# Attention ahead of two multilayer perceptrons: loads held to two at a time, one mask product per head, 512-column idle products, and new orders of work

**Profile.** The page is one execution under the profiler, slowest core; times in us unless marked ns, Lnnn a source line. Parts: engine busy times, 40 slices in busy tenths (PEclk is TensorE's granted clock), DMA queues, the critical chain, the costliest instruction groups (busy, mean ns, idle before and its releaser), DMA issues.

```text
span 620.5 us, 11974 instructions
## 1 busy us (share of the span) xinstructions
PE 609.3 (98%) x4692; PEld 568.8 (92%) x4692; DVE 361.7 (58%) x798; ACT 222.1 (36%) x508; POOL 281.5 (45%) x232
## 2 busy tenths in 40 slices
PE   7889999999999999999999999999999999999998
PEld 6779999999999999989989989989989989989987
DVE  3567487757658597846446446446446456455452
ACT  2468563533443345432322322232232232232210
POOL 2668963352353388873353353353353353350300
PEclk9669999999999999999999999999999999999999
DMA  8741202120120110020030030030030030010012
GB/s 310 266 125 42 98 1 69 68 70 0 69 69 2 57 60 23 12 96 31 22 116 1 20 117 1 6 125 8 3 123 11 2 115 21 1 70 1 0 52 101
DMA packets 16807, 36.96 MB, mean 60 GB/s; under 512 B 2928, under 2 KB 3440, under 8 KB 16752
## 3 DMA queue, kind: packets, MB, share of 16 engines
q1 hardware_dynamic: 16608, 35.91, 17.0%
q10 hardware_dynamic: 144, 0.29, 0.1%
HBM read 33.84 MB, written 2.36 MB: 58 GB/s over the span
## 4 chain that ended last, share of the span: by engine, by line
PE 98%; issue 1%; DVE 0%
PE ps L1286 31%; PE ps L1288 31%; PE ps L1287 30%; PE ps L1275 2%; PE ps L1244 1%; PE ps L1233 1%; PE ps L1283 1%; PE ps L1218 1%; PE ps L1222 0%; DVE y L1031 0%; DVE ones L1035 0%
## 5 line engine op out<-in xcount | busy, mean ns | idle before, releaser
L1286 PE MATMUL ps<-xf_hi,wa_hi 128*128 128x288 f32 x672 | 200.0, 298 | 0.0
L1287 PE MATMUL ps<-xf_lo,wa_hi 128*128 128x288 f32 x672 | 198.9, 296 | 0.0
L1288 PE MATMUL ps<-xf_hi,wa_lo 128*128 128x288 f32 x672 | 198.2, 295 | 0.0
L502 POOL TENSOR_TENSOR wb_lo<-raw_b,wb_hi 128x512 fp32r<-128x512 f32 x48 | 61.1, 1306 | 181.1 <-ACT wb_hi L658 181.1
L1286 PEld LDWEIGHTS ps<-xf_hi,wa_hi 128*128 128x128 f32 x672 | 126.5, 188 | 0.8 <-ACT wa_hi L649 0.2
L1287 PEld LDWEIGHTS ps<-xf_lo,wa_hi 128*128 128x128 f32 x672 | 126.7, 189 | 0.5
L1288 PEld LDWEIGHTS ps<-xf_hi,wa_lo 128*128 128x128 f32 x672 | 127.0, 189 | 0.0
L1288 PE MATMUL ps<-wb_hi,h_lo 128*128 128x512 f32 (+1 forms) x292 | 113.0, 387 | 0.0
L1287 PE MATMUL ps<-wb_lo,h_hi 128*128 128x512 f32 (+1 forms) x292 | 113.0, 387 | 0.0
L1286 PE MATMUL ps<-wb_hi,h_hi 128*128 128x512 f32 (+1 forms) x292 | 112.8, 386 | 0.0
L1031 DVE SCALAR_TENSOR_TENSOR y<-ps,p_norm,y 128x512 f32<-128x512 f32 (+1 forms) x64 | 47.5, 743 | 103.0 <-PE ps L1288 103.0
(11 more groups left out here) (87 smaller groups left out, 787.2 us busy)
## 6 DMA issues: line engine op xcount, KB each, us to landing
raw_a<-in_wa SPq DMA_DIRECT2D x48, 256.0 KB, 3.5
raw_b<-in_wb SPq DMA_DIRECT2D x24, 512.0 KB, 4.1
q_buf<-in_q SPq DMA_DIRECT2D x8, 288.0 KB, 7.1
v_loc<-in_v_near SPq DMA_DIRECT2D x4, 512.0 KB, 5.0
result<-y SPq DMA_DIRECT2D x8, 256.0 KB, 2.0
k_buf<-in_k SPq DMA_DIRECT2D x7, 288.0 KB, 7.5
v_str<-in_v_far SPq DMA_DIRECT2D x4, 384.0 KB, 6.3
k_buf<-in_k ACTq DMA_DIRECT2D x1, 288.0 KB, 4.4
```

What stands on the lines that cost most here:

```text
L502: nc.gpsimd.tensor_tensor(wb_lo[:, :, cols], raw_b[:, :, cols], wb_hi[:, :, cols].bitcast(F32), ALU.subtract).then_inc(s_wb_lo, 1)
L1286: nc.tensor.matmul(dst, a_hi, b_hi, start=first, stop=False)
L1287: nc.tensor.matmul(dst, a_hi, b_lo, start=False, stop=False)
L1288: return nc.tensor.matmul(dst, a_lo, b_hi, start=False, stop=last)
```

**Old kernel.**

- time, median of 3 runs: 622.05 us (621.69 to 623.39)
- profiled execution, its own time: 622.3 us
- profiled execution, span: 620.5 us
- PE busy: 609.3 us (98% of the span)
- DVE, ACT, POOL busy: 361.7, 222.1, 281.5 us
- chain that ended last: PE 98%, issue 1%

**Computes.**

```python
# q, k, v: 2 x 8 heads x 576 x 64. Heads 0-3: mask_local; heads 4-7: mask_strided.
mask_local = (rel >= 0) & (rel < 32)
mask_strided = (rel >= 0) & (pos[None, :] % 32 == pos[:, None] % 32)
scores = np.where(masks, np.matmul(q, k.T) / sqrt(64), -1e9)
attn = np.exp(scores - max(scores))
x = (attn / (sum(attn) + 1e-09)) @ v              # reshaped to 1152 tokens x 512

h = np.maximum(x @ w_in, 0.0)                     # 512 x 2048
x = h * h @ w_out                                 # 2048 x 512

p = domain_probs / (domain_probs.sum(-1, keepdims=True) + 1e-09)
for e in range(4):                                # 512 x 1024, 1024 x 512
    out += p[:, e:e + 1] * (np.maximum(x @ w1[e], 0.0) @ w2[e])
```

**Change tried.** Ahead of and between the loads of the attention, the list of SyncE now waits for earlier loads to have landed, so that about two are under way at a time; the order of the loads is new, and the first weights come in parts. The mask of a local pair is written by one product per head, with a wider mask tile, in place of one product and a small one (`never`). The idle products have 512 columns and fp32r operands; eight run at the start in place of twelve of 128 columns in fp32, and eight more stand before the first transposes. The four sums of the first weights go from GpSimd to VectorE. The orders of all four lists in the attention and the first block are new. The lists of ScalarE and VectorE change on in the same manner behind what is shown, among `wb_high`, `h_high`, `x_high(1, ...)`, `third_sum`, `y_tile` and `h_low` of block 0.

```diff
...
-    LOCAL_CONSTANTS = 8
-    CONSTANTS = LOCAL_CONSTANTS + 5
+    LOCAL_CONSTANTS = 7
+    CONSTANTS = LOCAL_CONSTANTS + 2 + 5
...
         across = [at(f"across{i}", [P, P], at_masks + i * P * 4, F32R) for i in range(2)]
-        mask_local = at("mask_local", [P, KW], at_masks + 2 * P * 4, F32R)
-        mask_strided = at("mask_strided", [P, SW], at_masks + (2 * P + KW) * 4, F32R)
-        never = at("never", [P, STRIDE], at_masks + (2 * P + 2 * KW) * 4)
+        mask_local = at("mask_local", [P, LOCAL_GROUPS, KW], at_masks + 2 * P * 4, F32R)
+        at_more = at_masks + (2 * P + LOCAL_GROUPS * KW) * 4
+        mask_strided = at("mask_strided", [P, SW], at_more, F32R)
+        ones = at("ones", [P, P], at_more + KW * 4, F32R)
         v_loc = at("v_loc", [P, 2, 2, 8, DH], at_xf_lo + XF)
...
-        at_raw_prob = at_masks + (2 * P + 2 * KW + STRIDE) * 4
+        at_raw_prob = at_more + (KW + P) * 4
         raw_prob = at("raw_prob", [P, PROBS, 2, GROUPS, KW + 1], at_raw_prob)
...
         warm = little("warm", [P, 1])
-        ones = at("ones", [P, P], at_wb)
         smax = little("smax", [P, 2, 2, GROUPS])
...
+        LOW_ON_VECTOR = (T2,)
         BLOCKS1 = 2 * MOE1_SUBS
...
-            def load_a(s):
+            def load_a(s, parts=range(4)):
                 if s > 0:
...
                     sp.wait_ge(s_wa_lo, FORMS * s)
-                for i in range(4):
+                for i in parts:
                     sp.dma_start(raw_a[:, i, :, :], wa[s, :, i, :, :]).then_inc(s_raw_a, 16)
-            def load_b(s):
+            def load_b(s, parts=range(2)):
                 if s > 0:
...
                     sp.wait_ge(s_wb_lo, KT * s)
-                for i in range(2):
+                for i in parts:
                     sp.dma_start(raw_b[:, 2 * i:2 * i + 2, :], wb[s, :, 2 * i:2 * i + 2, :]).then_inc(s_raw_b, 16)
...
+            def landed_qk(n):
+                sp.wait_ge(s_q_in[n % QK_BUFS], 16 * (n // QK_BUFS + 1))
+                sp.wait_ge(s_k_in[n % QK_BUFS], 16 * (n // QK_BUFS + 1))
+            def landed_v(n):
+                b, pair = divmod(n, PAIRS)
+                sp.wait_ge(s_v_in[pair], (32 if is_local(n) else 16) * (b + 1))
+            def landed_a(parts):
+                sp.wait_ge(s_raw_a, 16 * parts)
             load_qk(0)
             load_qk(1)
+            landed_qk(0)
             load_qk(2)
+            landed_qk(1)
+            load_a(0, (0, 1))
+            landed_qk(2)
             load_v(0)
+            load_a(0, (2, 3))
+            landed_v(0)
             load_qk(3)
-            load_a(0)
+            landed_a(4)
+            load_v(1)
+            landed_qk(3)
             load_qk(4)
-            load_v(1)
+            landed_v(1)
+            load_v(2)
+            landed_qk(4)
             load_qk(5)
-            load_v(2)
+            landed_v(2)
+            load_v(3)
+            load_shares()
+            landed_qk(5)
             load_qk(6)
-            load_v(3)
+            landed_v(3)
+            load_v(4)
+            landed_qk(6)
             load_qk(7)
-            load_v(4)
+            landed_v(4)
             load_v(5)
-            load_b(0)
+            landed_qk(7)
+            load_v(6)
+            landed_v(5)
             load_v(7)
-            load_shares()
-            load_v(6)
+            landed_v(6)
+            load_b(0, (0,))
+            landed_v(7)
+            load_b(0, (1,))
             for s in range(1, SUBS):
...
             across_blocks(across[0], 4)
-            done(nc.gpsimd.memset(mask_local[:, :].bitcast(F32), 0.0))
-            done(nc.gpsimd.affine_select(out=mask_local[:, :], in_=mask_local[:, :].bitcast(F32),
-                                         compare_op=ALU.is_ge, fill=MASKED / SCALE, base=-1,
-                                         pattern=[[1, KW]], channel_multiplier=-1))
-            done(nc.gpsimd.affine_select(out=mask_local[:, :], in_=mask_local[:, :].bitcast(F32),
-                                         compare_op=ALU.is_ge, fill=MASKED / SCALE, base=STRIDE,
-                                         pattern=[[-1, KW]], channel_multiplier=1))
-            done(nc.gpsimd.memset(never[:, :], MASKED / SCALE))
+            first = across[0][:, 0:QW]
+            done(nc.gpsimd.affine_select(out=first, in_=first.bitcast(F32), compare_op=ALU.not_equal, fill=1.0,
+                                         base=-QW, pattern=[[-1, QW]], channel_multiplier=1))
+            band = mask_local[0:QW, :, :]
+            done(nc.gpsimd.memset(mask_local[:, :, :].bitcast(F32), 0.0))
+            done(nc.gpsimd.affine_select(out=band, in_=band.bitcast(F32), compare_op=ALU.is_ge,
+                                         fill=MASKED / SCALE, base=-1, pattern=[[0, LOCAL_GROUPS], [1, KW]],
+                                         channel_multiplier=-1))
+            done(nc.gpsimd.affine_select(out=band, in_=band.bitcast(F32), compare_op=ALU.is_ge,
+                                         fill=MASKED / SCALE, base=STRIDE, pattern=[[0, LOCAL_GROUPS], [-1, KW]],
+                                         channel_multiplier=1))
+            done(nc.gpsimd.memset(mask_local[QW:2 * QW, 0, 0:STRIDE].bitcast(F32), MASKED / SCALE))
...
                     pool.wait_ge(s_pv, NP - 2)
-                if i == 0 and k == T3:
-                    pool.wait_ge(s_xf_lo, T2 + 1)
+                if i == 0 and k - 1 in LOW_ON_VECTOR:
+                    pool.wait_ge(s_xf_lo, k)
                 src = x_blocks(c)[0].get(k, t_form[:, c, k, :, :])
...
             normalised(1)
-            normalised(2)
-            sums(0, S1)
-            sums(0, S3)
-            normalised(3)
-            sums(0, S2)
             wa_low(0, A11)
-            sums(0, S4)
-            normalised(4)
-            x_low(0, B11)
             wa_low(0, A12)
             wa_low(0, S2)
+            normalised(2)
+            normalised(3)
+            x_low(0, B11)
             wa_low(0, S3)
+            wa_low(0, A22)
+            normalised(4)
             normalised(5)
+            wa_low(0, S1)
             normalised(6)
...
             normalised(7)
-            wa_low(0, A22)
             x_low(0, T3)
             x_low(0, T4)
-            wa_low(0, S1)
             x_low(0, T1)
+            wa_low(0, S4)
             x_low(0, B22)
-            wa_low(0, S4)
             wb_low(0, 0)
...
-            nc.scalar.activation(warm[:, :], ones[:, 0:1], ACT.Exp)
+            nc.scalar.activation(warm[:, :], ones[:, 0:1].bitcast(F32), ACT.Exp)
             exps(0)
...
             exps(2)
+            pT_copy(1, 0)
+            wa_high(0, A11)
             att_out(0)
-            pT_copy(1, 0)
+            wa_high(0, A12)
+            wa_high(0, S2)
             pT_copy(1, 1)
             exps(3)
-            wa_high(0, A11)
+            wa_high(0, S3)
+            att_out(1)
+            wa_high(0, A22)
+            x_high(0, B11)
             pT_copy(2, 0)
             pT_copy(2, 1)
-            wa_high(0, A12)
-            wa_high(0, S2)
+            wa_high(0, S1)
             exps(4)
-            att_out(1)
+            att_out(2)
+            exps(5)
             pT_copy(3, 0)
-            x_high(0, B11)
-            wa_high(0, S3)
-            att_out(2)
             pT_copy(3, 1)
-            exps(5)
-            wa_high(0, A22)
+            wa_high(0, S4)
+            att_out(3)
             pT_copy(4, 0)
-            att_out(3)
+            exps(6)
             pT_copy(4, 1)
-            exps(6)
-            att_out(4)
             pT_copy(5, 0)
-            wa_high(0, S1)
             pT_copy(5, 1)
             x_high(0, B21)
+            att_out(4)
             exps(7)
             x_high(0, T2)
-            x_high(0, T3)
-            att_out(5)
             pT_copy(6, 0)
             pT_copy(6, 1)
+            att_out(5)
+            x_high(0, T3)
             first_product(0)
-            wb_high(0, 0)
             att_out(6)
+            pT_copy(7, 0)
             x_high(0, T4)
-            pT_copy(7, 0)
             pT_copy(7, 1)
...
                 dve.wait_ge(s_xf_lo, FORMS * i + k)
-                nc.vector.tensor_tensor(xf_lo[:, c, k, :, :], t_form[:, c, k, :, :], xf_hi[:, c, k, :, :].bitcast(F32),
+                if k == T2:
+                    dve.wait_ge(s_t[i], t_done(i, T4))
+                src = x_blocks(c)[0].get(k, t_form[:, c, k, :, :])
+                nc.vector.tensor_tensor(xf_lo[:, c, k, :, :], src, xf_hi[:, c, k, :, :].bitcast(F32),
                                         ALU.subtract).then_inc(s_xf_lo, 1)
+            def first_sum(k):
+                s1, s2, s3, s4 = (s_form[:, i, :, :] for i in range(4))
+                if k == S1:
+                    dve.wait_ge(s_raw_a, 64)
+                    nc.vector.tensor_tensor(s1, raw_a[:, 2, :, :], raw_a[:, 3, :, :], ALU.add).then_inc(s_s, 1)
+                elif k == S3:
```

(115 more changed lines are left out.)

**Forecast.** TensorE was taken to set the end in the attention before about 50 us, losing time to stalls and a low clock; 7.5 + 6 + 1.5 - 1 - 5 = 9 us gained, so 613 us, range 606 to 619 us.

**Effect.** Change in run time: -0.45%.

| | before | after |
|---|---|---|
| time, median | 621.84 us (619.09 to 623.62, 20 runs) | 619.0 us (617.16 to 621.38, 20 runs) |
| profiled execution, its own time | 622.3 us | 618.16 us |
| profiled execution, span | 620.5 us | 616.4 us |
| first products of scores start | 6.92 us | 5.30 us |
| outputs of block 0 start ("end of the head") | 61.19 us | 57.03 us |

The ratio of the times is 0.9955 (95% interval 0.9941 to 0.9968): 2.8 us faster, where 9 us had been forecast; 619.0 us is the upper edge of the stated range. The first row of the outputs of block 0 is taken as the end of the head; in every kernel of this study what lies behind it took 559.2 to 559.4 us, so all differences are made in the first 56 to 65 us. The two profiled executions differ by 4.1 us, 1.3 more than the medians; a profile is one draw.

What follows compares the result with a forecast made beforehand.

Steps and rivals of the forecast that it cites:

- stalls of TensorE in the middle of runs: Attention head: standstills of 3.22, 1.64 and 2.61 us, instructions held up behind deep data queues; waiting for loads gains 7.5 us.
- time at the lower clock: 10 to 50 us: 21 us at 1.2 GHz, expected to hang on the stalls; some 9 us available, 6 taken.
- mask products: Attention head: the small mask products, 2.1 us busy, go; gain 1.5 us.
- warm-up and idle products: Start and before first transposes: shorter warm-up than the old 5.1 us, but eight idle products added; together cost 1 us.
- waits for other engines and loads: 10 to 50 us: with TensorE some 14 us quicker, VectorE, ScalarE and GpSimd chains become the waits; 5 us given back.

Runs made afterwards that it cites:

- three loads and the sums on GpSimd: The changed kernel with about three loads under way instead of two and the four sums of the first weights on GpSimd again; 620.35 us, ratio 0.9975.
- free loads: The changed kernel with every wait for a landing taken out of the load list, load order kept and buffers still protected; 622.63 us, ratio 1.0003.

**Why the prediction was right in its direction and wrong in its size.**

The forecast was 613 us, 9 us less; measured were 619.0 against 621.84 us, 2.8 us less (ratio 0.9955, 0.9941 to 0.9968). The profiled executions differ by 4.1 us, all of it in the first 61 us. The terms of the forecast beside what these two executions show, in us gained ("head": all up to the first product of the first perceptron's second layer, 61.2 us before and 57.0 after):

```
term                                         forecast   profiled
stalls of TensorE in the middle of runs           7.5        6.0
time at the lower clock                           6.0        2.6
mask products                                     1.5        1.95
warm-up and idle products                        -1.0       -1.6
waits for other engines and loads                -5.0       -4.8
sum                                               9.0        4.2
```

- **The lower clock, 6 us: this is the step that failed.** The forecast let the low stretches hang on the stalls alone. In the kernel before they did stand behind stalls (20.5 us at 1.2 GHz, from 15.8 and from 36.3 us). With the stalls nearly gone, 10.2 us at 1.2 GHz remained, behind waits for VectorE (1.71 us up to 10.04 us) and for ScalarE and the values of pair 1 (1.00 us up to 20.20 us). The forecast had itself set 5 us of such waits, and did not charge them to the clock. Mask and clock together cut the real work of TensorE by 4.5 us (47.5 to 43.0), where 7.5 had been set; less the mask's 1.95 the clock gave about 2.6, an estimate. The price of a low us was nearly right (6 us for 21, against 2.6 for 10.3); how many go was not.
- **Stalls of 7.5 us, taken as instructions held up behind loads: the cause was right, the size too large.** They shrank to 1.4 us. In all kernels the stalls over 0.4 us stand only at counts about 126 products apart, as do the 16 KB fetches of instructions; 64 added waits moved the places by 14 to 16 products. With every wait for a landing taken out of the changed kernel, 5.1 us of stalls came back and it took 622.6 us. But 1.4 us is partly luck: the other kernels with the limit had 1.2 to 5.4 us, and the changed kernel with nothing but 64 waits put ahead of its first product had 4.2 us.
- **"I give back 5 us" for waits on other engines: right in sum (4.8 us with the short gaps), not in kind.** TensorE now waits for VectorE 1.7, for ScalarE and the values of pair 1 1.9, for keys 0.6 us and in short pieces besides. The forecast had named only the chains of the other engines; loads are in it too. In the chain that ended last, the loads of keys and values follow each other up to 37 us. And the waits are not a fixed discount on what the other terms gain: stalls and waits together are 7.5 us before and 6.0 to 10.4 us in every other kernel run.
- **The mask, 1.5 us: nearly right.** Its products take 1.95 us less. Putting the old mask back into the changed kernel costs 2.0 us (621.0 us), part of it by a later start and larger stalls.
- **Warm-up and idle products, a cost of 1 us: about right in sum, and it hid the largest lever.** The idle products take 1.6 us more than before, but the first scores start 1.6 us earlier. A delay there goes through to the end: first scores 2.7 to 3.4 us later made the kernels 2.8 to 3.5 us slower. A warm-up of 4 in place of 12 products in the kernel before, and nothing else, took 618.9 us.
- **Adding the terms failed.** The load list alone changes nothing (622.3 us), the rest without the waits for landings nothing (622.6 us), mask or warm-up alone 2.5 to 3.3 us each, both together 618.65 us. The same earlier start is counted in mask and warm-up, and behind it, what one part spares is waited away for the next instructions or the next load.

**The main cause of the 2.8 us:** the limit on loads, in the new order of work. With the waits for landings alone taken out, the changed kernel took 622.6 us and the gain was gone: stalls went from 1.4 to 5.1 us and the time at 1.2 GHz from 10.2 to 20.4 us. It needs the rest of the change, for in the kernel before it gains nothing. In the two profiled executions 6.0 us less of stalls and 4.5 us less real work stand against 4.8 us of new waits and 1.6 us more idle products, a net of 4.2 us; that of the medians is 2.8 us. What loads still cost was shown by leaving out the loads of the second batch: 615.8 us, with stalls of 0.2 us.

It is not the only way to this time: the shorter warm-up alone gives as much without any limit. Three things stay open. How the 2.8 us divide between the parts can't be given, since the parts don't add, and the new orders of work were not run alone. Why a fetch starts late (which load, which engine of the DMA) was not isolated. And what a high clock all through the head would be worth was not tried; without the eight idle products before the first transposes the profile had 6.8 us more at 1.2 GHz, and the time stayed as it was (619.4 us).

**What to carry to other kernels.**

A stall of TensorE in the middle of like products, with no releaser, is to be counted, not explained by its operands: if the counts are multiples of one number in several kernels, it is the instruction supply. Here it cost 7.5 us where many small products (72 in 1.0 us) ran and the DMA engines moved over 360 GB/s (10 to 25 us). A limit on loads under way trades such stalls for later landings: it brought nothing in the order of work that wants its keys early (a wait of 3.4 us for them), and all of the gain in the other. The granted clock fell behind waits of 1.0 and 1.7 us as it had behind stalls, so a stall that becomes a wait has not yet given the clock back. Before anything fine, look at the first product that needs data: a warm-up that ends later than the first landing costs its excess at least one to one here (1.8 us of start, some 3 us of time).

**What was not expected of the hardware.**

- A wait already satisfied costs TensorE's queue some 54 ns, an estimate: 64 of them moved the first product from 1.05 to 4.50 us.
- TensorE resumed 1.2 to 1.6 us after the end of the packet with its instructions, so a fetch that starts when the last instruction is used costs 2.4 us even when its packet is quick (34.65 to 37.01 us, the packet 0.97 us of it).
- The granted clock is 1.00 in the first 10 us of every kernel named here, yet the first 72 products of scores took 1.54 us behind a warm-up of 4 products and 1.01 us behind one of 12. The column does not show this early state.
- Executions of one kernel spread by up to 8.6 us (616.2 to 624.8 us with three loads and the sums on GpSimd; 619.6 to 625.4 with free loads, 619.1 to 623.6 before, 617.2 to 621.4 after), and the spread does not follow the depth of the queues alone: with deep queues and a warm-up of one product it was 1.4 us (616.9 to 618.3), with the loads of the second batch left out 2.2 us (615.2 to 617.4), six executions each. What makes it was not found.
